# Attention loads in a new order, the first queries in two parts, and two copies placed ahead of the exps

**Profiler page.** The page is one execution under the profiler, slowest core; times in us unless marked ns, Lnnn a source line. Parts: engine busy times, 40 slices in busy tenths (PEclk is TensorE's granted clock), DMA queues, the critical chain, the costliest instruction groups (busy, mean ns, idle before and its releaser), DMA issues.

```text
span 332.7 us, 7022 instructions
## 1 busy us (share of the span) xinstructions
PE 323.5 (97%) x2788; PEld 291.2 (88%) x2788; DVE 223.5 (67%) x523; ACT 166.8 (50%) x409; POOL 125.9 (38%) x131
## 2 busy tenths in 40 slices
PE   6889999999999999999999999999999999999995
PEld 6767887888998899889999999989898989999884
DVE  5769788463129980354586885899997677857662
ACT  3778887755233232444701703677736355536532
POOL 7557787956529999402996000000000000000000
PEclk9999999999999999999999999999999999999999
DMA  7867787600403200163000000000000003100005
GB/s 246 233 193 236 256 265 234 224 3 2 126 2 110 95 2 0 49 215 149 31 2 1 2 1 0 2 0 0 2 0 0 2 0 126 66 0 1 3 0 189
DMA packets 9313, 25.50 MB, mean 77 GB/s; under 512 B 1216, under 2 KB 1216, under 8 KB 9280
## 3 DMA queue, kind: packets, MB, share of 16 engines
q1 hardware_dynamic: 9280, 25.05, 23.1%
HBM read 21.90 MB, written 3.15 MB: 75 GB/s over the span
## 4 chain that ended last, share of the span: by engine, by line
PE 91%; DMA 6%; SPq 1%; ACT 1%; issue 1%; DVE 1%; DVEq 0%
PE bank L1156 27%; PE bank L1158 26%; PE bank L1157 26%; PE bank L1147 4%; PE bank L1134 3%; PE bank L1114 3%; DMA qT<-in_q 2%; DMA vw<-in_vw 2%; PE bank L1124 1%; PE bank L1209 1%; DMA kT<-in_k 1%; DMA out<-obuf_most 1%; ACT P L621 0%; PE bank L1214 0%; DVE obuf_most L981 0%
## 5 line engine op out<-in xcount | busy, mean ns | idle before, releaser
L621 ACT ACTIVATE P<-P,nmax 128x120 f32<-128x120 f32 x96 | 36.7, 384 | 16.5 <-DVE nmax L872 16.5
L1157 PE MATMUL bank<-wo2l,hg_h 128*128 128x512 f32 x96 | 37.7, 392 | 0.0
L1005 DVE SCALAR_TENSOR_TENSOR cbuf<-hbuf,cw,cbuf 128x768 f32<-128x768 f32 x32 | 32.5, 1015 | 7.6 <-ACT cbuf L710 7.3
L1156 PE MATMUL bank<-B_h,A_h 128*128 128x384 f32 x104 | 35.1, 338 | 0.0
L1158 PE MATMUL bank<-B_h,A_l 128*128 128x384 f32 x104 | 35.0, 336 | 0.0
L1158 PE MATMUL bank<-wsT_h,vn_l 128*128 128x384 f32 x96 | 32.1, 334 | 0.0
L1156 PE MATMUL bank<-wsT_h,vn_h 128*128 128x384 f32 x96 | 32.1, 334 | 0.0
L1157 PE MATMUL bank<-wsT_l,vn_h 128*128 128x384 f32 x96 | 32.1, 334 | 0.0
L537 POOL TENSOR_TENSOR P<-P,rinv 128x480 f32<-128x480 f32 x24 | 23.6, 986 | 17.9 <-DVE rinv L860 17.6
L872 DVE CUSTOM_DVE_ANT_0 P<-bank,mask 128x120 f32<-128x120 f32 x96 | 21.3, 278 | 8.7 <-PE bank L1124 8.4
L563 POOL TENSOR_TENSOR A_l<-A_raw,A_h 128x1024 fp32r<-128x1024 f32 x7 | 18.1, 2628 | 19.5 <-DVE A_raw L912 19.5
(11 more groups left out here) (150 smaller groups left out, 882.2 us busy)
## 6 DMA issues: line engine op xcount, KB each, us to landing
vw<-in_vw SPq DMA_DIRECT2D x16, 288.0 KB, 4.2
kT<-in_k SPq DMA_DIRECT2D x8, 384.0 KB, 5.5
qT<-in_q SPq DMA_DIRECT2D x8, 384.0 KB, 4.3
stage<-in_wsT SPq DMA_DIRECT2D x6, 384.0 KB, 3.0
out<-obuf_most SPq DMA_DIRECT2D x9, 256.0 KB, 2.1
stage<-in_w SPq DMA_DIRECT2D x4, 512.0 KB, 3.5
wo2r<-in_wo SPq DMA_DIRECT2D x4, 512.0 KB, 5.5
wi_most<-in_w_in SPq DMA_DIRECT2D x3, 512.0 KB, 6.1
```

What stands on the lines that cost most here:

```text
L621: a.activation(P[:, i % NP_, j, :], P[:, i % NP_, j, :], ACT.Exp, bias=nmax[:, c:c + 1], scale=-1.0, accum_out=rsum[:, c, 0:1]).then_inc(e ...
L1005: vv.scalar_tensor_tensor(out=c, in0=h[:, t:t + S], scalar=cw[:, t * GC + gc:t * GC + gc + 1], in1=c, op0=ALU.mult, op1=ALU.add).then_inc( ...
L1156: t_.matmul(dst, lhs[0](c), rhs[0](c), start=first, stop=False, skip_group_check=more)
L1157: t_.matmul(dst, lhs[0](c), rhs[1](c), start=False, stop=False, skip_group_check=more)
```

**Timings so far.**

| what | value |
|---|---|
| device time, median of 3 runs | 335.55 us (333.7 to 337.27) |
| profiled execution, its own time | 334.47 us |
| its span in the trace | 332.7 us |
| TensorE busy | 323.5 us (97%) |
| VectorE / ScalarE / GpSimd busy | 223.5 / 166.8 / 125.9 us |
| chain that ended last | TensorE 91%, DMA 6% |
| granted TensorE clock | full speed in all 40 slices |
| DMA engines busy, first 60 us | 75.7% |
| loads, us from issue to landing (median) | values 4.2, keys 5.5, queries 4.3, `w_in` quarters 6.1 |
| size of a load | values 2 x 288 KB, keys 384 KB, queries 384 KB, `w_in` quarter 512 KB |

**Computes.**

```python
k_sum = k.reshape(B, H, nb, block, D).max(axis=3)
v_sum = v.reshape(B, H, nb, block, D).mean(axis=3)
scores_l = scale * q @ k^T, kept where |i - j| < 16
scores_s = scale * q @ k_sum^T + log(block)
a = softmax(concat([scores_l, scores_s]))
x = a @ concat([v, v_sum])                 # to (2, 768, 512)
h = relu(x @ w_in); u, v = halves of h     # gated stage, 1024 wide
x = (u * (w_spatial @ norm(v) + b)) @ w_out
h = relu(x @ w_in2); c = conv3(h)          # second stage, 1024 wide
out = (h * sigmoid(c)) @ w_out2
```

**Patch.** For pairs 2 to 5 the sync engine asks for the values first, then the keys, then the queries, and then the quarter of `w_in`; what each load waits for is changed with the order. The queries of pair 0 come in two transfers, of 256 and of 512 columns, and slot 0 waits for the first alone. The "vp" of pairs 0 and 1 (slots 1 and 4) are issued by TensorE straight after the scores of the slot, ahead of the filler transposes, and ScalarE copies their result before that slot's exps instead of behind them.

```diff
--- before.py
+++ after.py
@@ -62,6 +62,7 @@
     WARM = 15
     SLOTS = NG + 5
     FIRST_VT = 6
+    PLACED_FIRST = (1, 4)
 
     ctx = ExitStack()
     with ctx:
@@ -193,6 +194,7 @@
 
         k_in = [sem(f"k_in{i}") for i in range(NQB)]
         q_in = [sem(f"q_in{i}") for i in range(NQB)]
+        q_first_in = sem("q_first_in")
         v_in = [sem(f"v_in{i}") for i in range(NVB)]
         stage_in = [sem(f"stage_in{i}") for i in range(NST)]
         wi_in = [sem(f"wi_in{i}") for i in range(KC)]
@@ -374,7 +376,12 @@
             def load_q(p):
                 if p >= NQB:
                     sp.wait_ge(qk_done, GP * (p - NQB + 1))
-                sp.dma_start(qT[:, p % NQB, :], qT_in[p]).then_inc(q_in[p % NQB], 16)
+                if p == 0:
+                    first = GT * TQ
+                    sp.dma_start(qT[:, 0, 0:first], qT_in[0, :, 0:first]).then_inc(q_first_in, 16)
+                    sp.dma_start(qT[:, 0, first:S], qT_in[0, :, first:S]).then_inc(q_in[0], 16)
+                else:
+                    sp.dma_start(qT[:, p % NQB, :], qT_in[p]).then_inc(q_in[p % NQB], 16)
 
             def load_v(p):
                 if p >= NVB:
@@ -397,24 +404,43 @@
                 sp.dma_start(wi_raw(c), w_in[c * 128:(c + 1) * 128, :]).then_inc(wi_in[c], 16)
 
 
-            for p in range(NP):
-                if p >= 2:
-                    sp.wait_ge(q_in[(p - 1) % NQB], 16 * ((p - 1) // NQB + 1))
+            def k_landed(p):
+                sp.wait_ge(k_in[p % NQB], 16 * (p // NQB + 1))
+
+            def q_landed(p):
+                sp.wait_ge(q_in[p % NQB], 16 * (p // NQB + 1))
+
+            def v_landed(p):
+                sp.wait_ge(v_in[p % NVB], 32 * (p // NVB + 1))
+
+            for p in range(2):
                 load_k(p)
-                if p >= 2:
-                    sp.wait_ge(v_in[(p - 1) % NVB], 32 * ((p - 1) // NVB + 1))
                 load_q(p)
-                if p >= 2:
-                    sp.wait_ge(k_in[p % NQB], 16 * (p // NQB + 1))
+                load_v(p)
+            for p in range(2, 2 + KC):
+                q_landed(p - 1)
+                load_v(p)
+                if p == 2:
+                    v_landed(1)
+                else:
+                    sp.wait_ge(wi_in[p - 3], 16)
+                load_k(p)
+                v_landed(p)
+                load_q(p)
+                k_landed(p)
+                load_wi(p - 2)
+            for p in range(2 + KC, NP):
+                q_landed(p - 1)
+                load_k(p)
+                v_landed(p - 1)
+                load_q(p)
+                k_landed(p)
                 load_v(p)
                 if p >= FIRST_VT:
                     if p > FIRST_VT:
                         sp.wait_ge(vT_reduced, p - FIRST_VT)
-                    sp.wait_ge(q_in[p % NQB], 16 * (p // NQB + 1))
+                    q_landed(p)
                     sp.dma_start(vT[:, :], vT_in[p]).then_inc(vT_in_done, 16)
-                if 2 <= p < 2 + KC:
-                    sp.wait_ge(q_in[p % NQB], 16 * (p // NQB + 1))
-                    load_wi(p - 2)
             sp.dma_start(cw[:, :], cw_in2).then_inc(cw_in, 16)
             for n in range(len(items)):
                 load_item(n)
@@ -614,6 +640,9 @@
                     if n >= 2:
                         act.wait_ge(pv_done, n - 1)
                     a.activation(pT[:, n % 2, :], PTB[0:KA, :], ACT.Copy).then_inc(pT_act, 1)
+                if i in PLACED_FIRST:
+                    for u in fills_at[i]:
+                        take(u)
                 if i < NG:
                     for j in range(GT):
                         c = i * GT + j
@@ -622,7 +651,7 @@
                                      bias=nmax[:, c:c + 1], scale=-1.0,
                                      accum_out=rsum[:, c, 0:1]).then_inc(exp_done, 1)
                 for u in fills_at[i]:
-                    if u[0] != "piece":
+                    if u[0] != "piece" and i not in PLACED_FIRST:
                         take(u)
 
             def v_std(t):
@@ -1103,7 +1132,12 @@
                     pe.wait_ge(k_in[p % NQB], 16 * (p // NQB + 1))
                     if p == 0:
                         pe.wait_ge(kpads, 2)
-                    pe.wait_ge(q_in[p % NQB], 16 * (p // NQB + 1))
+                    if p == 0:
+                        pe.wait_ge(q_first_in, 16)
+                    else:
+                        pe.wait_ge(q_in[p % NQB], 16 * (p // NQB + 1))
+                if i == 1:
+                    pe.wait_ge(q_in[0], 16)
                 if i >= 1:
                     pe.wait_ge(max_ready, GT * i)
                 for h in range(2):
@@ -1242,9 +1276,11 @@
             for i in range(SLOTS):
                 if i < NG:
                     scores(i)
+                for u in fills_at[i] if i in PLACED_FIRST else ():
+                    dense(u)
                 for _ in range(6 if i == 0 else 4 if i < 3 else 0 if i > 7 or any(u[0] == "vs" for u in fills_at[i]) else 3):
                     t_.transpose(bank[1][:, 0:128], ident[:, :], ident[:, :])
-                for u in fills_at[i]:
+                for u in fills_at[i] if i not in PLACED_FIRST else ():
                     if u[0] == "piece":
                         piece(*u[1:])
                     else:
```

**Predicted.** TensorE was taken to bound the kernel, busy for 97% of the span. Minus 1.1 plus 0.1, about 1 us less than 335.55, gave 334.5 us, range 332.6 to 336.4.

**After the run.** The edit cost 0.64% of the run time.

| | kernel before | kernel after |
|---|---|---|
| device time, median of 22 runs each | 334.23 us (333.07 to 337.27) | 336.77 us (333.72 to 339.94) |
| ratio after / before | | 1.0064, 95% interval 1.0045 to 1.0082 |
| profiled execution, its own time | 334.47 us | 336.73 us |
| its span | 332.7 us | 335.0 us |

The ratio is estimated from fast runs alone (19 of the 22 of the kernel after), so it is not the quotient of the two medians. The change made the kernel slower by 0.64%, about 2.1 us. The prediction was 334.5 us, 332.6 to 336.4, worked out from 335.55 us, the median of three runs; from the 334.23 us of all 22 the same sum gives 333.2 us.

The account below looks back on a forecast made before the run.

Parts of the forecast that it names:

- The 1.1 us to be won: TensorE's 1.09 us wait before pair 2's value sums goes, as its values land near 15: minus 1.1 us.
- The step that failed: Pairs 3 to 5: values asked for earlier should not take the gain back; flights shorten with fewer loads under way.
- The slower case that was named: Keys of pairs 3 to 5 wait for weights, late three times, about 340 us; 0.07 for slower by over 1%.
- The copies ahead of the exps: Slot 1's exps start 0.2 us later, reaching slot 3's scores; earlier GpSimd spreading returns about as much in transposes.
- The queries in two transfers: Slot 0 starts up to 0.3 us earlier, but pair 0's values may land later: 0 to plus 0.1 us.

Follow-up runs that it names:

- the first four experiments: Kernel before with the load order alone, 1.0116; with split queries alone, 1.0026; kernel after without the keys' wait for weights, 1.0092; with whole queries, 1.0046.

**Why the prediction was wrong.**

**The main cause.** The change paces the loads of pairs 3 to 5 so that at most two are under way at a time: each load waits for the one two places ahead of it in the order, where keys and queries had waited for the one three places ahead. That made loads late, and the kernel took 1.0064 (1.0045 to 1.0082) of the time before, some 2.1 us more. The order of the loads is not to blame. The new order with every load waiting three places back took 0.9977 (0.9939 to 1.0015) of the kernel before, with two places back 1.0116 (1.006 to 1.0172); the old order with two places back throughout took 1.007 (1.0041 to 1.0098). From 10 to 50 us of the traces the DMA engines moved 9.35 MB in the kernel before and 8.71 in the kernel after, 10.48 with three places back throughout and 8.61 in the old order with two. The missing 0.64 MB would take 2.7 us at the old 234 GB/s, an estimate, beside a loss of 2.1 us.

**The 1.1 us to be won came, in the trace.** The prediction took 1.1 us off for TensorE's wait for pair 2's values. The 1.09 us are gone, and so are 0.28 us of idle time behind them: from slot 5 to slot 6 TensorE took 1.66 us less. So, in spite of a start 1.3 us late in slot 1, it was 1.05 us ahead at slot 11. Part of that is not the order's: 0.75 us of it came between slots 9 and 10, where the kernel before had a gap of 0.49 us, and the kernel with the old order and only the first queries in two parts made up the same 0.75 us there. The values went out 1.7 us earlier (12.06 against 13.77) and not the 3.2 us assumed, as pair 1's queries, for which they wait, landed later in that execution; it was enough. The timed run that could show the gain alone, the new order three places back, gives 0.9977 with an interval that holds both 1.1 us and nothing.

**The step that failed** was to put the new pacing at nothing because of the time of flight: values "asked for earlier" were not to take the gain back, and keys that wait for a quarter of the weights were to be well because "the flights get shorter with fewer loads under way". By the page's medians they did get shorter for keys (5.5 to 4.2 us), quarters (6.1 to 4.3) and queries (4.3 to 3.9), though not for values (4.2 to 4.4). But what feeds TensorE is bytes per microsecond, and these fell from 234 to 218 GB/s: the mean of the four flights shrank by a sixth (5.0 to 4.2), and the number under way by a fifth (from two and three by turns to two). A pair needs 1.90 MB (576 + 384 + 384 + 512 KB of 1024 bytes) and TensorE takes some 8.2 us for one (the value sums of pairs 3 and 4 began at 28.02 and 36.24 in the kernel before): 231 GB/s. The kernel before moved 234, and the values of pair 3 landed 0.13 us before their use. At 218 GB/s a pair's loads take 8.7 us, by the same estimate, and something comes late: in the kernel after the keys of pairs 4 and 5 (VectorE waits 2.31 and 0.79 us) and, behind them, the transposed values of pair 6 (VectorE waits 1.62 us); in the old order with two places back, whose last loads are values and quarters, the values of pair 3 (TensorE waits 3.01 us). That 231 of 234 GB/s were needed could be read before the run; by how much the new pacing would lower the 234 could not.

The Trainium skill has a rule that lies near, on its page "DMA: Bandwidth & Descriptors", Rules for kernel authors: to overlap a transfer with compute, issue it early and wait for it late, because the fixed setup cost then overlaps. It speaks of compute and not of loads that wait for one another; that holding loads back costs time is shown here by the timed runs alone, and whether the setup cost is what it costs is not shown.

**The slower case that was named** was near the place and wrong in its price and its cause. It had keys behind quarters late three times, at 6.1 plus 5.5 us a round against some 8 us of TensorE work, and 340 us; those terms make some 3.6 us a round, more than its 340 us holds. Measured rounds of quarter plus keys were 8.3, 9.8 and 8.4 us (4.25 + 4.04, 6.92 + 2.92, 4.00 + 4.37) against 8.2 us of TensorE work; the first was within the slack, so keys were late twice. And taking this one wait away left the time at 1.0092 (1.0058 to 1.0126) of before: values, queries and quarters still waited for the load two places ahead, and only 8.94 MB were moved from 10 to 50 us. The 0.07 for anything slower by over 1% was argued from this case alone; a loss of under 1% had no mechanism in the prediction, and the time lay 0.4 us above the range.

**The copies ahead of the exps** (the placed sums of slots 1 and 4, copied by ScalarE before the exps) were to cost 0.2 us in slot 1 and to return about as much. The first exp of slot 1 came 1.37 us after the scores of that slot (11.56 less 10.19) instead of 1.16, the wait at slot 3 was 0.76 us instead of 0.55, and slot 4 followed slot 3 after 2.68 us instead of 2.90: 0.2 us lost and given back, in these two traces. No run has the copies alone. The kernel after with its queries in one transfer took 1.0046 (1.001 to 1.0081), and without the copies too 1.0116 (1.006 to 1.0172, six executions); the intervals overlap, so whether the copies win anything stays open.

**The queries in two transfers** were put at 0 to 0.1 us. Slot 0 did start earlier, by 0.57 us (4.81 against 5.38) where up to 0.3 was expected, and TensorE then stood 2.85 us for the values of pair 0, as said. Alone the split measured 1.0026 (0.9994 to 1.0058). Whether it costs 0.3% or nothing stays open.

**What to carry to other kernels.**

When loads are paced by waits for earlier loads, count how many are under way at each issue and compare bytes per microsecond with what the compute consumes; a reorder that quietly drops the count by one here and there can cost more than the wait it removes. Shorter flights are no sign of health: they are what fewer loads under way look like. To test an order, hold the count fixed, and to test the count, hold the order.

**What the runs showed of the hardware.**

Loads of 384 to 576 KB from one queue ran at 198 to 219 GB/s where all four loads of a pair waited two places back, at 223 GB/s where one of them waited three places back, at 234 and 237 GB/s where two did, and at 262 GB/s where all did (10 to 50 us of one trace each, waits for compute among it).

A wait for a load can cost TensorE more than its length. In the kernel before with the new order alone, two places back, TensorE stood 3.00 us, and the granted clock fell behind it, to half (1.2 GHz) for a whole stretch of 4 us. The windows of that kernel; columns are the stretch, its length, busy us (and count) of PE, PEld, DVE, ACT and POOL, granted clock, DMA share, GB/s:

```profile
26.00:30.00 4.00, 4.00 (x103) 3.34 (x97) 3.22 (x20) 2.86 (x13) 3.14 (x4) 1.00 0.60 184
30.00:34.00 4.00, 1.00 (x29) 0.90 (x28) 1.45 (x6) 1.66 (x10) 2.68 (x3) 0.85 0.21 80
34.00:38.00 4.00, 4.00 (x71) 3.49 (x66) 2.17 (x12) 2.16 (x10) 1.05 (x2) 0.50 0.90 242
38.00:42.00 4.00, 4.00 (x91) 3.33 (x87) 2.73 (x15) 2.50 (x10) 2.44 (x4) 0.79 0.52 171
```

From the scores of slot 9 to those of slot 11 it took 7.58 us without a further wait of TensorE (33.29 to 40.87), where the kernel before took 5.53 (30.02 to 35.55): 2 us on top of the 3. In the old order with two places back TensorE stood 3.01 us before 30.71, and the clock fell too, but the price was smaller: from slot 8 to slot 11 that kernel took 3.86 us longer than the kernel before, this one 5.11. Its windows:

```profile
26.00:30.00 4.00, 1.70 (x52) 1.35 (x50) 2.73 (x18) 3.81 (x18) 3.73 (x5) 1.00 0.88 268
30.00:34.00 4.00, 3.29 (x68) 2.81 (x72) 1.27 (x4) 0.66 (x2) 1.14 (x2) 0.77 0.51 161
34.00:38.00 4.00, 4.00 (x79) 3.47 (x72) 2.96 (x19) 2.54 (x13) 1.87 (x3) 0.81 0.85 244
```

The Trainium skill, page "TensorE: Matmul & The Clock Gate", Part 1, names two states, 2.4 GHz when busy and 1.2 GHz after idling, and both traces agree: after the wait the clock was at half and later at full speed again, and the values between are stretches with some of each.

The profiled execution of the kernel after shows no such fall: TensorE stood 2.85 us ahead of 9.39 and kept its clock at 1.00, so the clock is not what made that one slow. Nor does it carry the loss in the others: the 9 executions of the kernel after with a mean granted clock of 0.998 or more had a median of 336.0 us, against 333.6 us for 23 such of the kernel before, taken with the first four experiments; of those taken together on one chip, the old order with two places back had 335.7 us (4 such), the kernel before 333.5 (17) and the new order with three places back 332.9 (9). But it adds to it: 13 of 22 executions of the kernel after had a lower clock and a median of 337.5 us, against 6 of 29 of the kernel before, at 336.0. That waits for loads are what brings the clock down in them is not shown, as only one execution of each kernel was profiled.
